# Delta-rule attention into two expert layers: Gram products of rounds 1 to 5 made ahead of the first expert block

### Which function is being tuned?

```python
k_n = k / (np.linalg.norm(k, axis=-1, keepdims=True) + 1e-06)
for t in range(S):
    y[:, :, t] = np.einsum('bhd,bhde->bhe', q[:, :, t], state)
    v_old = np.einsum('bhde,bhd->bhe', state, kt)
    state = state + bt[:, :, :, None] * np.einsum('bhd,bhe->bhde', kt, vt - v_old)
...
g = x @ w_gate                                   # 384 -> 1536
x = g / (1 + exp(-g)) * (x @ w_val) @ w_out      # 1536 -> 384
h = x @ w_in                                     # 384 -> 2048
x = where(h > 0, h, exp(min(h, 0)) - 1) @ w_out  # 2048 -> 384
```

### What was edited?

The Gram products of rounds 2 to 4 are made ahead of the first coupling, after those of rounds 0 and 1, and those of round 5 just before the first gated block. Their keys are loaded into areas of their own over 112 partitions (both heads of a pair in one transfer, from one array that replaces two), by a queue that waits for earlier loads before it issues later ones. Their blocks go to DRAM once and are fetched when the round is solved. The diagonal blocks of round 0 are no longer sent to DRAM: ScalarE and VectorE copy them from PSUM, and VectorE transposes them in SBUF. Warming matmuls are fewer; round 1 does 2 instead of 5 of its 14 parts of the elimination ahead of the loop; SyncE alone places the inverses of round 0; the first up product takes all products with x_hi first. LOOK and its products are gone from the loop.

```diff
-LOOK = {2: 3, 3: 12, 4: 24, 5: 35}
...
+WARM = 22
+
+AHEAD = (2, 3, 4, 5)
+BEFORE, EARLY = 2, 14
...
+        keys = {2: k_two, 3: k_three, 4: k_four, 5: k_five}
+        ahead = {2: (left2, right2), 3: (left3, right3), 4: (left4, Gr), 5: (Dt, Wt)}
...
         def fetch_block(eng, r, i):
             o = slice(LB * i, LB * i + LB)
-            eng.dma_start(Lsys[o], scrG[r % 2, i].rearrange("s n t -> n s t")).then_inc(d_gi, 16)
+            if r in AHEAD:
+                src = (ahead_right if i % 2 else ahead_left)[r - 2, o]
+            else:
+                src = scrG[i]
+            eng.dma_start(Lsys[o], src.rearrange("s n t -> n s t")).then_inc(d_gi, 16)
...
+            def load_keys(r, k):
+                a, b = PC * CK * k // 2, PC * CK * (k + 1) // 2
+                sp.dma_start(keys[r][0:PR].rearrange("p t c -> p (t c)")[:, a:b], kq[r * PR:r * PR + PR, a:b]).then_inc(d_k[r], 16)
+
+            def load_queries():
...
+            def spill_ahead(r):
+                sp.wait_ge(e_g, grams_until(r))
+                sp.dma_start(ahead_left[r - 2], ahead[r][0][:]).then_inc(d_ahead[r - 2], 16)
+                for i in (1, 3):
+                    o = slice(LB * i, LB * i + LB)
+                    sp.dma_start(ahead_right[r - 2, o], ahead[r][1][o]).then_inc(d_ahead[r - 2], 16)
+
             def spill_blocks(r):
...
+            def fetch_low(r):
+
+                sp.wait_ge(t_b1, 2 * (r - 1))
+                for i in (1, 3):
+                    o = slice(LB * i, LB * i + LB)
+                    sp.dma_start(Gl[o, r % 2], ahead_left[r - 2, o]).then_inc(d_low, 16)
 
             def place_inverses(r):
-                for i in range(2 if r == 0 else NB):
+                for i in range(NB):
                     place_inverse(sp, r, i)
...
+            sp.dma_start(MA[0:D, 1, 0].rearrange("p t c -> p (t c)"), kq[PR:PR + D, 0:PC * CK]).then_inc(d_k[1], 16)
+
+            sp.wait_ge(d_first[FIRST - 1], 32)
+            load_keys(2, 0)
+            sp.wait_ge(d_k[1], 32)
+            load_keys(2, 1)
+            load_keys(3, 0)
+            sp.wait_ge(d_k[2], 32)
+            load_keys(3, 1)
             for k in range(2):
                 t = slice(NPAIR * k, NPAIR * k + NPAIR)
-                sp.dma_start(MA[0:CK, 0, 1, t, :].rearrange("p t c -> p (t c)"),
-                             kqa[0:CK, (PC + t.start) * CK:(PC + t.stop) * CK]).then_inc(d_q[k], 16)
-            sp.dma_start(bet[:].rearrange("p r t -> p (r t)"), beta).then_inc(d_bet, 16)
-            spill_blocks(0)
-            fetch_blocks(0)
+                if k == 1:
+                    sp.wait_ge(d_k[3], 32)
+                    spill_blocks(1)
+                for m, a, b in ((MA, 0, CK), (MB, ODD, PR)):
+                    sp.dma_start(m[a:b, 0, 1, t, :].rearrange("p t c -> p (t c)"),
+                                 kq[a:b, (PC + t.start) * CK:(PC + t.stop) * CK]).then_inc(d_q[k], 16)
+            sp.wait_ge(d_q[0], 32)
+            load_keys(4, 0)
+            sp.wait_ge(d_q[1], 32)
+            load_keys(4, 1)
+            load_kv(0, 0)
+            sp.wait_ge(d_k[4], 32)
+            load_kv(0, 1)
+            spill_ahead(2)
+            place_inverses(0)
+            fetch_blocks(1)
+            load_queries()
             sp.wait_ge(d_gi, 16 * NB)
-            load_kq(1, 0)
-            load_kq(1, 1)
-            for k in range(2):
-                load_kv(0, k)
             load_w(0)
-            spill_blocks(1)
+            sp.wait_ge(d_qa, 32)
             load_w(1)
...
+            sp.wait_ge(d_gw[0], 16)
+            load_keys(5, 0)
+            load_keys(5, 1)
+            sp.wait_ge(d_gw[1], 16)
+            sp.wait_ge(t_g, grams_until(4))
             load_w(2)
+            sp.wait_ge(d_ahead[0], 48)
...
             for g in range(FIRST):
-                mask_cross(0, g)
+                dve.wait_ge(t_g, g + 1)
+                for k in range(2):
+                    o = slice(ODD + LB * k, ODD + LB * k + LB)
+                    last = ops.tensor_copy(Gr[o, FP * g:FP * g + FP, :], by_pair(gram_bank[g], FP)[o, :, LB * k:LB * k + LB])
+                last.then_inc(diag_high, 1)
+            dve.wait_ge(diag_low, FIRST)
+            dve.wait_ge(diag_high, FIRST)
+
+            ops.transpose(Lsys, Gr.rearrange("p t c -> p c t")).then_inc(systems, 1)
+            dve.wait_ge(systems, 1)
             coefficients(0)
             some(0, 0, 1)
             turn(0)
             turn_norms(0)
             scale_values(0)
-            split_w(0)
-            split_w(1)
+            for g in range(FIRST):
+                mask_cross(0, g)
+            dve.wait_ge(zeros, 3)
+            add_state(0)
             coefficients(1)
             turn_norms(1)
+            rest_of(1)
             mask_cross(1, 0)
-            dve.wait_ge(zeros, 3)
-            add_state(0)
             mask_cross(1, 1)
-            rest_of(1)
+            split_w(0)
             mask_cross(1, 2)
+            mask_cross(1, 3)
+            split_w(1)
             some(1, 0, EARLY)
             some(1, 1, EARLY)
-            mask_cross(1, 3)
             add_state(1)
-            some(1, 2, EARLY)
             for k in range(KT):
                 split_first_x(k)
-            some(1, 3, EARLY)
-            some(1, 4, EARLY)
             for t in range(NR * FG):
...
-                act.wait_ge(t_g, groups_until(r - 1) + g + 1)
-                p, t = by_pair(pC[:], GP), slice(GP * g, GP * g + GP)
-                copy(Gl[:, r % 2, t, :], p[:, :, 0:LB])
-                copy(Gr[:, t, :], p[:, :, LB:CK]).then_inc(e_g, 1)
+            def take_ahead(r, g):
+                act.wait_ge(t_g, FIRST * r + g + 1)
+                if r == 4:
+                    act.wait_ge(d_go, 16 * NB)
+                p, t = by_pair((last_bank if r == 5 else gram_bank)[g], FP), slice(FP * g, FP * g + FP)
+                copy(ahead[r][0][:, t, :], p[:, :, 0:LB])
+                copy(ahead[r][1][:, t, :], p[:, :, LB:CK]).then_inc(e_g, 1)
 
...
             for g in range(FIRST):
-                take_gram(0, g)
-            act.wait_ge(e_g, FIRST)
-            for i in (2, 3):
-                spill_block(act, 0, i)
-            act.wait_ge(d_go, 16 * NB)
-            for i in (2, 3):
-                fetch_block(act, 0, i)
+                act.wait_ge(t_g, g + 1)
+                for k in range(2):
+                    o = slice(LB * k, LB * k + LB)
+                    last = copy(Gr[o, FP * g:FP * g + FP, :], by_pair(gram_bank[g], FP)[o, :, LB * k:LB * k + LB])
+                last.then_inc(diag_low, 1)
+            act.wait_ge(diag_high, FIRST)
+            for g in range(FIRST):
+                copy(Gl[:, 0, FP * g:FP * g + FP, :], by_pair(gram_bank[g], FP)[:, :, 0:LB]).then_inc(e_g, 1)
             root(0)
             for g in range(FIRST):
                 take_gram(1, g)
-            split_w(0)
-            split_w(1)
-            act.wait_ge(turned, 1)
-            for i in (2, 3):
-                place_inverse(act, 0, i)
+            for r in AHEAD[:-1]:
+                for g in range(FIRST):
+                    take_ahead(r, g)
             take_couplings(0)
             take_corners(0)
             root(1)
             take_u(0)
             take_outputs(0)
+            split_w(0)
             take_u(1)
+            split_w(1)
             take_outputs(1)
             act.wait_ge(e_y, chunks_until(1))
+            act.wait_ge(d_ahead[0], 48)
             for q in range(H // 2):
                 move_x(act, 0, 1, q)
+            take_ahead(5, 0)
             for k in range(KT):
                 split_first_x(k)
+            take_ahead(5, 1)
             for t in range(NR * FG):
                 gate(t)
+                if t == 0:
+                    take_ahead(5, 2)
+                    take_ahead(5, 3)
...
-                    if g % 2 == 0:
-                        pe.wait_ge(d_kq[2 + g // 2], 32)
-                    pe.wait_ge(e_g, FIRST)
-                p = by_pair(gram_bank[g], FP)
+                    pe.wait_ge(d_k[r], 32)
+                    if r < 5:
+                        pe.wait_ge(e_g, FIRST * (r - 1) + g + 1)
+                    else:
+
+                        pe.wait_ge(e_a, crosses_until(1))
+                        if g == 3:
+                            pe.wait_ge(e_s, chunks_until(1))
+                p = by_pair((last_bank if r == 5 else gram_bank)[g], FP)
                 for i in range(FP):
                     t = FP * g + i
-                    mm(p[ODD:CH, i], MA[0:D, r, 0, t, :], MA[0:D, r, 0, t, :])
-                    last = mm(p[0:CK, i], MB[ODD:PR, r, 0, t, :], MB[ODD:PR, r, 0, t, :])
+                    a, b = (keys[r][0:D, t, :], keys[r][ODD:PR, t, :]) if r in AHEAD else (MA[0:D, r, 0, t, :], MB[ODD:PR, r, 0, t, :])
+                    mm(p[ODD:CH, i], a, a)
+                    last = mm(p[0:CK, i], b, b)
                 last.then_inc(t_g, 1)
...
             def couple(r):
                 pe.wait_ge(turned, 2 * r + 1)
```

(113 more changed lines are left out.)

91 lines of the change are left out of this document (51 added, 40 removed).

### What did one profiled run look like?

How to read it: one execution, slowest core, us unless ns; L and a number is a source line. 1 busy time by engine, 2 the same in 40 slices (tenths; PEclk the granted TensorE clock), 3 DMA queues, 4 the chain that set the end, 5 groups by cost and what they waited for, 6 DMA issues and landing times.

```text
span 1060.4 us, 22099 instructions
## 1 busy us (share of the span) xinstructions
PE 1039.5 (98%) x9804; PEld 862.8 (81%) x9804; DVE 645.3 (61%) x1037; ACT 414.0 (39%) x611; POOL 12.8 (1%) x17
## 2 busy tenths in 40 slices
PE   7889999999999999999999999999999999999998
PEld 6678888888888888887788888788888888888887
DVE  4978636885595589579544565554544545445444
ACT  1243443444343443443444554433333333333332
POOL 3000000000000000000000000000000000000000
PEclk9889999999999999999999999999999999999999
DMA  7717427441844275243334663100101010010000
GB/s 160 204 47 193 121 67 220 147 103 52 241 125 109 76 213 144 67 158 90 96 99 134 193 202 104 60 0 22 39 1 60 1 43 18 1 60 1 30 0 30
DMA packets 79567, 98.91 MB, mean 93 GB/s; under 512 B 53712, under 2 KB 53840, under 8 KB 79472
## 3 DMA queue, kind: packets, MB, share of 16 engines
q1 hardware_dynamic: 73056, 93.31, 31.2%
q10 hardware_dynamic: 6416, 4.20, 1.6%
HBM read 77.04 MB, written 12.58 MB: 85 GB/s over the span
## 4 chain that ended last, share of the span: by engine, by line
PE 91%; DVE 6%; DMA 1%; issue 1%; ACT 1%; SPq 0%; ACTq 0%; DVEq 0%
PE pU L827 36%; PE pD L827 23%; PE pC L827 20%; PE pF L827 12%; DVE area L445 2%; DVE area L449 2%; DVE w_lo L493 1%; DVE area L418 0%; DVE h_raw L512 0%; DMA area<-blocks_G 0%; ACT y L620 0%; DVE h_lo L516 0%; DMA blocks_G<-area 0%; DMA area<-kqb 0%; DMA x_raw<-area 0%
## 5 line engine op out<-in xcount | busy, mean ns | idle before, releaser
L522 DVE TENSOR_SCALAR eh_raw<-pU 128x512 f32<-128x512 f32 x96 | 66.4, 691 | 177.2 <-PE pU L827 177.1
L827 PEld LDWEIGHTS pC<-area 48*64 48x64 f32 (+4 forms) x5504 | 146.0, 128 | 31.2 <-issue 24.8
L827 PE MATMUL pC<-area 32*32 32x32 f32 (+5 forms) x5504 | 155.6, 214 | 7.2 <-DMA area<-kqb 3.6
L704 ACT ACTIVATE eh_raw<-eh_raw 128x512 f32<-128x512 f32 x96 | 60.7, 632 | 189.6 <-DVE eh_raw L522 189.6
L620 ACT ACTIVATE w_hi<-w_raw 128x1152 fp32r<-128x1152 f32 x72 | 83.9, 1165 | 92.4 <-DMA w_raw<-w 92.4
L827 PE MATMUL pU<-x_hi,w_hi 128*128 128x512 f32 x288 | 115.7, 402 | 4.2 <-DVE x_lo L502 4.2
L827 PE MATMUL pU<-x_lo,w_hi 128*128 128x512 f32 x288 | 112.8, 392 | 0.0
L827 PE MATMUL pU<-x_hi,w_lo 128*128 128x512 f32 x288 | 112.7, 391 | 0.0
L827 PE MATMUL pU<-x_hi,e_hi 128*128 128x512 f32 x288 | 112.0, 389 | 0.0
L827 PE MATMUL pU<-x_lo,e_hi 128*128 128x512 f32 x288 | 112.0, 389 | 0.0
L827 PE MATMUL pU<-x_hi,e_lo 128*128 128x512 f32 x288 | 112.0, 389 | 0.0
(11 more groups left out here) (91 smaller groups left out, 1690.0 us busy)
## 6 DMA issues: line engine op xcount, KB each, us to landing
w_raw<-w SPq DMA_DIRECT2D x72, 576.0 KB, 3.9
area<-kv SPq DMA_DIRECT2D x12, 768.0 KB, 11.4
e_raw<-w SPq DMA_DIRECT2D x16, 384.0 KB, 4.5
area<-kqa SPq DMA_DIRECT2D x10, 512.0 KB, 7.0
x<-y SPq DMA_DIRECT2D x6, 768.0 KB, 6.1
x_raw<-x SPq DMA_DIRECT2D x6, 768.0 KB, 5.8
area<-kqb SPq DMA_DIRECT2D x10, 384.0 KB, 8.8
blocks_G<-area SPq DMA_DIRECT2D x22, 128.0 KB, 3.8
```

Source lines behind the costliest of these rows:

```text
L522: ops.tensor_scalar_min(eh_raw[:, t % 3], pU[:, t % 2], 0.0).then_inc(low_done, 1)
L704: nc.scalar.activation(h, h, ACT.Exp).then_inc(exp_done, 1)
L827: return nc.tensor.matmul(out, lhsT, rhs, start=start, stop=stop)
```

### What were the times without the change?

| | before |
|---|---|
| median of 3 runs | 1062.94 us (1062.65 to 1064.45) |
| profiled execution | 1062.19 us |
| its span | 1060.4 us |
| TensorE busy | 1039.5 us (98%) |
| VectorE busy | 645.3 us (61%) |
| ScalarE busy | 414.0 us (39%) |
| chain that ended last | PE 91%; DVE 6%; DMA 1%; issue 1%; ACT 1% |
| DMA | 98.91 MB, mean 93 GB/s |
| first up product of the gated layer starts | 77.06 us |

### Did it help?

The kernel now needs 1.2% less time.

| | before | after |
|---|---|---|
| median | 1062.80 us (1060.56 to 1064.45) | 1048.88 us (1047.83 to 1051.80) |
| ratio | | 0.9883, 95% interval 0.9866 to 0.9900 |
| span of the profiled execution | 1060.4 us | 1046.1 us |
| first transpose of round 0's inverses starts | 44.55 us | 38.33 us |
| first coupling starts | 46.62 us | 45.55 us |

The account below looks back on a forecast made before the run. The prediction took TensorE to bound the kernel from the first expert block on, with the first round's chain setting the start. It summed 1063 - 5 - 17 - 1 + 2 = 1042 us, 8 times in 10 between 1035 and 1052.

Parts of the forecast that it names:

- the trip through DRAM: First round, ahead of the first coupling: round 0's blocks skip some 7.5 us of transfers for a 2.02 us VectorE turn; -5 us.
- Gram products that leave the loop: Gated loop, bound by TensorE: eight groups of 32 Gram products leave, 8 x 2.24 = 18 us; counted as -17.
- the order of the first up product: Gated layer's start: the first up product starts from x_hi and need not wait 0.70 us for x_lo; -1 us.
- stalls: Behind the first x: three of fourteen parts of round 1's elimination move onto a VectorE already busy 9.59 of 10 us; +2 us.
- TensorE only keeping warm under the elimination: Before the first coupling: three rounds of Gram products go under VectorE's elimination, where TensorE only keeps warm; part of the -17.
- The strongest way to the other side: Late round 4 keys and round 0 values delay the first coupling some 12 us, saturated VectorE another 12; 1065 us; slower 0.03.

### Why was the prediction right in direction and range, and three of its terms wrong in size?

The forecast was 1042 us, from 1063 less 5 for the trip through DRAM, less 17 for Gram products that leave the loop, less 1 for the order of the first up product, plus 2 for stalls. The time was 1048.9 us, in the range of 1035 to 1052 us but 7 us above the forecast.

**The main cause of the gain is TensorE's own time.** The loop of gated blocks is bound by TensorE, and eight groups of 32 Gram products of 2.01 us each, with 0.23 us more for the group behind each, left it. That is 8 x 2.24 = 17.9 us, of which 17 were put into the sum. With eight dead groups put back at their old places and nothing else changed, the kernel took 1066.9 us instead of 1048.9, 18.0 us more. The traces show the price by itself: the stretch from the first down group to round 1's coupling, which used to hold two of the groups, took 39.25 us before, 34.77 in the changed kernel and 39.26 with the dead groups, so 4.48 us for two. This step was right. From the first down group to the end the dead groups cost 13.2 us in the traces, because some 5 us of stalls went with them; that the medians give the full price to 0.1 us is luck, with times from 1063.7 to 1070.7 us. The same kernel shows that all else in the change together costs: it is 4.8 us slower than the kernel before (2.7 to 6.9 us).

**The 5 us for the trip through DRAM were counted where they arise, not where they have to arrive.** The elimination did end 6.2 us earlier, but the first coupling began 1.07 us earlier, the first x transfer 0.2 us earlier, and the first up product 0.44 us later. The step failed in taking a lead on one engine as a lead of the kernel. Three things ate it. First, the Gram products of round 4 now stand ahead of the coupling and wait 1.2 us for their keys; they end with ScalarE's last copy at 40.8 us. Second, 14 warming matmuls follow, at 4.76 us. The prediction had TensorE only keeping warm under the elimination, but in the trace these matmuls stand between round 4's products and the coupling and run when the elimination is over: the first transposed inverses were ready at 40.4 us. With these matmuls left out the coupling began at 40.3 us and the kernel took 1044.4 us, 4.5 us less. Third, TensorE stood still for 1.88 us inside the first corners, with no wait in the profile, against 0.66 us before. That the lead can travel was seen in the kernel before with the trip taken out and the first two rounds in the new order: the x transfer was issued 5.4 us earlier. Even there only 2.3 us reached the first up product, since VectorE had other work in front of the split of x, and the kernel took 1060.0 us, a gain of 0.15% with an interval that holds zero. So the term was mis-sized in either case, by 3 us for VectorE's other work alone. How much of the lead of 0.2 us is real can't be said: three more kernels that do the same work up to the first coupling issued the x transfer at 72.5 to 75.6 us, later than the 71.0 us of the kernel before.

**The order of the first up product was worth 0.3 us and not 1.** The forecast had this product win 1 us by starting from x_hi, without x_lo. With the old order put back, the stretch from the first x transfer to the first down group took 15.25 us, against 15.0, and the kernel took the same time, 1048.9 us. In the changed kernel the Gram products of round 5 still occupy TensorE when x_lo is ready, so there was little to win. That stretch is 1.1 us shorter than before for another reason: TensorE comes to the first up matmuls from those products and runs them at the full granted clock, in 0.39 us, where many took 0.63 us after an idle time of 4.24 us, at a granted clock of 0.50. This gave 1.8 us from the first up product to the first down group, and it is all of the lead of 1.33 us there. The forecast had no such term.

**The stalls were 5 us and not 2, and VectorE's load is one of two causes.** The forecast put 2 us on a VectorE that gets three more parts of round 1's elimination inside the loop. From the first down group to the end the kernel gained 13.0 us (14.3 less 1.33) where 17.9 us of work had left, so 4.9 us were lost. Of these, 3.0 us lie between the couplings of rounds 1 and 2. There the corners started 0.62 us late by VectorE's lateness, as the mechanism of the forecast has it, stopped for 0.35 us without a wait, and then a down group ran at half clock, 3.85 instead of 2.26 us. With the three parts moved ahead of the loop again VectorE had 3.39 us to spare and the wait for it was gone, but the corners stopped for 0.97 us, the group stayed slow at 3.43 us, and the stretch was no shorter, 102.8 us against 102.4. With the warming left out it was the other way round: no stop, a wait of 0.82 us behind VectorE, and the same group at 3.84 us. So each of the two was followed by the slow group without the other, though not always: with the dead groups a stop of 0.92 us and with all loads at once a wait of 0.82 us left the clock as it was. How the 3.0 us divide between them stays open. Another 1.8 us are a gap of the same kind in round 4's corners, in a stretch that took 90.3 us against 88.4 before; two of the kernels tried here, the one with the dead groups and the one with the trip taken out, had no such gap and took 88.3 us for it. The kernel before has its gap (1.41 us) one round later, which gives 1.1 us back. Some 1.1 us more lie between the couplings of rounds 2 and 4, where round 4's coupling waited 0.56 us for VectorE. The 5 us are those of one execution: with the warming left out the same account gives 2.5 us, with the three parts moved 3.2, and with the old order of the first up product 5.2.

**The strongest way to the other side** was forecast as late loads, because few are under way at a time, and a saturated VectorE, at 12 us each. TensorE waited 1.2 us for the keys of round 4. The few loads at a time do make these keys late: with the waits between the loads taken out they were there by 28.4 us instead of 33.1. But that kernel took 1055.1 us, 6.2 us more by the medians, and TensorE stood still for 5.27 us in the middle of a Gram group while the DMA engines were full, so that it came to round 4's keys at 38.0 us instead of 33.2. At the first down group its trace was 3.9 us behind. Another 5.3 us of the trace came from 12 us at half clock behind a stop in round 4's corners, which the changed kernel also has, at full clock; so how much of the 6.2 us belongs to the loads stays open. The page of the profile lists a DMA queue for instructions, with 77 packets and 1.26 MB, 16 KB each. The Trainium skill says on the page Runtime: NRT & Kernel Launch, in Instruction fetch mechanics, that an engine's instructions are brought in blocks of 16 KiB over a DMA queue of its own while the current block runs, and that this is mostly hidden; the size of the packets agrees, and by that rule the 5.27 us would be a block that came late. What no row here shows is which block a gap waited for, so that cause stays inferred.

What stays open: how much of the remaining 4.8 us of cost belongs to each of the early loads, the 12 earlier Gram groups, the spill of their blocks and the placing of inverses by SyncE alone; the last was not tried by itself. Leaving out the warming gave 4.5 us back by the medians, about as much, but the two were measured on different kernels, and nothing shows that they are the same microseconds.

### What carries over to other kernels?

Work taken out of a stretch that one engine bounds is worth its own duration, and moving it is paid where it lands: follow what stands behind it in that engine's program order up to the next thing others wait for. A lead on one engine is worth what is left of it at the next rendezvous, so read each engine's queue in front of that point, filler such as warming matmuls included. Filler tied to another engine's progress should be dropped when real work has taken its place, since a backlog of it runs even when its purpose is gone; here that was worth 4.5 us. And trace more than one execution before a lead of a few microseconds at the start is believed: kernels with the same work up to that point differed by 4.5 us there.

### What did the runs show of the hardware?

TensorE stops in runs of small matmuls without a wait that the profile shows, after the same count of matmuls in different kernels: in round 1's corners behind 17 or 18 records in four of them (0.21 to 0.97 us), in round 4's behind 113 in three (1.23 to 2.01 us). An fp32 matmul of the attention stands as two records. Two kernels with the same matmuls had no stop in round 1's corners. The longest stop, 5.27 us, came with the DMA engines' share at 1.03.

After some of these stops the granted clock fell to its lower level, 1.2 GHz, though TensorE had been busy up to them, and the length of the stop doesn't tell which. After a stop of 0.97 us a down group took 3.43 us, and after one of 1.23 us the work ran at half clock for 12 us. In other kernels a stop of 0.92 us was followed by a group at full clock, 2.27 us, and so were stops of 1.41, 1.81 and 2.01 us, by groups of 2.26, 2.27 and 2.29 us. A wait for another engine does the same: behind one of 0.82 us the group took 3.84 us in one kernel and 2.29 us in another. So a small gap costs from its own length up to some 7 us (1.23 us and, behind it, matmul groups that took 5.7 us more than at full clock), which may also widen the scatter of a kernel's times.
